# A two-layer mixture of experts: the second layer's weight loads moved from SyncE's queue behind the first layer to ScalarE's queue in its last eight blocks

**Profile.** How to read it: one execution, slowest core, us unless ns; L and a number is a source line. 1 busy time by engine, 2 the same in 40 slices (tenths; PEclk the granted TensorE clock), 3 DMA queues, 4 the chain that set the end, 5 groups by cost and what they waited for, 6 DMA issues and landing times. The chain is left out here.

```text
span 2829.4 us, 79248 instructions
## 1 busy us (share of the span) xinstructions
PE 2594.8 (92%) x21956; PEld 2249.1 (79%) x21957; DVE 1625.4 (57%) x5409; ACT 1154.8 (41%) x2740; POOL 756.6 (27%) x715
## 2 busy tenths in 40 slices
PE   7877635999999999999999949999999999999997
PEld 4555435888888888888888838888888888888886
DVE  6877433777878778787778733333333333333332
ACT  1544544545544445454544413333333333333332
POOL 0688740222222222222222211111111111111111
PEclk9988856999999999999999969999999999999999
DMA  6543454122222222222221171111111111111110
GB/s 261 198 165 129 155 190 144 47 75 79 86 84 87 75 77 75 74 75 73 82 75 57 57 285 46 47 48 49 46 50 45 50 46 48 45 52 45 48 45 18
DMA packets 95434, 242.86 MB, mean 86 GB/s; under 512 B 17469, under 2 KB 35401, under 8 KB 88656
## 3 DMA queue, kind: packets, MB, share of 16 engines
q1 hardware_dynamic: 63968, 161.47, 17.5%
q0 software_dynamic: 29040, 75.94, 7.5%
q10 hardware_dynamic: 2304, 4.23, 0.4%
HBM read 144.14 MB, written 101.24 MB: 87 GB/s over the span
## 5 line engine op out<-in xcount | busy, mean ns | idle before, releaser
L1357 PE MATMUL m_y_ps<-wall,m_h 128*128 x9888 | 1132.9, 275 | 6.9 <-ACT m_h L1423 3.3
L1333 PE MATMUL m_h_ps<-m_xT,wall 128*128 128x256 f16 x9888 | 1117.5, 273 | 6.7 <-issue 3.4
L1357 PEld LDWEIGHTS m_y_ps<-wall,m_h 128*128 128x128 f16 x9888 | 962.0, 98 | 142.3 <-issue 13.1
L1333 PEld LDWEIGHTS m_h_ps<-m_xT,wall 128*128 x9888 | 969.2, 98 | 122.7 <-issue 7.9
L1423 ACT ACTIVATE m_h<-m_h_ps 128x512 f16<-128x512 f32 x824 | 483.7, 598 | 866.9 <-PE m_h_ps L1333 864.1
L1530 DVE SCALAR_TENSOR_TENSOR m_h<-m_h_ps,m_h 128x512 f16<-128x512 f32 x824 | 550.7, 689 | 373.9 <-ACT m_h L1423 362.0
L1706 POOL DMA_INDIRECT rows<-m_xout,m_dest x206 | 233.8, 1135 | 850.8 <-DVE m_xout L1614 817.4
L1706 POOL DMA_INDIRECT out<-m_xout,m_dest x206 | 200.3, 972 | 961.4 <-ACT m_xout L1431 928.1
L489 POOL DMA_INDIRECT rows<-rowbuf,dest x192 | 242.6, 1263 | 167.0 <-ACT rowbuf L532 115.2
L1442 ACT ACTIVATE m_sq<-m_y_ps 128x256 f32<-128x256 f32 x206 | 77.0, 379 | 355.7 <-PE m_y_ps L1357 355.7
L1431 ACT ACTIVATE m_xout<-m_y_ps,m_sc 128x256 f32<-128x256 f32 x412 | 172.3, 471 | 120.5 <-DVE m_sc L1566 109.2
(11 more groups left out here) (218 smaller groups left out, 1688.3 us busy)
## 6 DMA issues: line engine op xcount, KB each, us to landing
m_xin<-rows SPq DMA_DIRECT2D x206, 258.0 KB, 2.6
wall<-in_x_fold SPq DMA_DIRECT2D x16, 1536.0 KB, 7.7
m_wf<-in_moe_w SPq DMA_DIRECT2D x32, 512.0 KB, 5.7
w_parts<-m_wparts SPq DMA_DIRECT2D x16, 1024.0 KB, 8.5
wall<-w_parts SPq DMA_DIRECT2D x16, 1024.0 KB, 14.6
wall<-in_moe_w SPq DMA_DIRECT2D x20, 512.0 KB, 6.6
w2t<-in_w_turned SPq DMA_DIRECT2D x16, 512.0 KB, 3.5
rows<-zrow ACTq DMA_DIRECT2D x16, 258.0 KB, 8.0
```

Of the source, the lines that this page charges most:

```text
L1333: last = t.matmul(h_ps[:, f // 2, f % 2, :], w[:, wp, c, f * P:(f + 1) * P], xT[:, par, xp, c, :], start=(n == 0), stop=(n == 3 * KC - 1))
L1357: last = t.matmul(y_ps[:, r, 0:cols], h[:, par, hp, f, r * P:(r + 1) * P], w[:, wp, f, 0:cols], start=(n == 0), stop=(n == 3 * FC - 1))
```

**Old kernel.**

| | us |
|---|---|
| three runs, median | 2834.62 (2832.5 to 2835.73) |
| the profiled execution | 2831.34 |
| its span | 2829.4 |
| TensorE busy | 2594.8 (92%) |
| VectorE / ScalarE / GpSimd busy | 1625.4 / 1154.8 / 756.6 |

**Task.**

```
X = np.fft.fft(np.fft.fft(x, axis=1), axis=2).real.reshape(24576, 256)
...
expert_idx = np.argmax(logits, axis=1)      # layer 1: x @ w_gate
...                                         # layer 2: cosine with expert_emb, divided by tau
for e in range(E):
    mask = expert_idx == e
    h = np.maximum(x[mask] @ w1[e], 0.0)
    out[mask] = gate_w[mask, None] * (h @ w2[e])
```

**Patch.** Each expert gets a semaphore of its own for its weights. In layer one, ScalarE issues the load of w1 of expert e once the up of block 95 + e is done, and of w2 of expert e once the down of that block is done, each between its own activations. An expert's count of blocks in the table is now at least one, so that block 95 + e or an earlier one is the last of expert e. TensorE, in layer two, waits for expert e's weights ahead of block e (e from 0 to 7), and no longer for all sixteen loads ahead of block 0. Of the pad writes, experts 0 to 3 move to SyncE's queue, 4 to 7 stay on ScalarE's. To address single blocks, the last twelve-block group and the last steps of ScalarE's layer one, and blocks 2 to 7 of TensorE's layer two, stand outside loops. The arithmetic of the blocks stays.

```diff
--- before.py
+++ after.py
@@ -195,7 +195,7 @@
         enT = sb("enT", [P, KC, E])
 
         wall = sb("wall", [P, E, WEXP], F16)
-        w_ready = [sem(f"w_ready{l}") for l in range(2)]
+        w_ready = [sem(f"w_ready{e}") for e in range(E)]
         k = dict(small=small, ident=ident, tri=tri, ones=ones, ones_f=ones_f, zrow=zrow, wscale=wscale, winv=winv,
                  base=base, tau_b=tau_b, blocks=blocks, enT=enT, wall=wall, w_ready=w_ready,
                  tb=tb, tbi=tbi, bt=bt)
@@ -213,11 +213,11 @@
     eng.sem_inc(passed)
 
 
-def load_parts(sp, k, layer, w1_parts, w2_parts, e, q):
+def load_parts(eng, k, w1_parts, w2_parts, e, q):
 
     c0, src = ((0, w1_parts), (2 * KC * F, w2_parts))[q]
-    src = src[layer][e]
-    sp.dma_start(k["wall"][:, e, c0:c0 + src.shape[-1]], src).then_inc(k["w_ready"][layer], 16)
+    src = src[1][e]
+    eng.dma_start(k["wall"][:, e, c0:c0 + src.shape[-1]], src).then_inc(k["w_ready"][e], 16)
 
 
 def load_weight(sp, t, dst, q, done):
...
@@ -1142,7 +1143,7 @@
     cnti = k["tbi"]
     ch.step(v.tensor_scalar(cnti[:, 2, :], bs, 1.0, None, ALU.add))
     ch.step(v.tensor_tensor(cnt, bs, small[:, 18:18 + E], ALU.subtract))
-    ch.step(v.tensor_scalar(cnti[:, 0, :], cnt, float(BLK - 1), None, ALU.add))
+    ch.step(v.tensor_scalar(cnti[:, 0, :], cnt, 1.0, float(BLK - 1), ALU.max, ALU.add))
     ch.step(v.tensor_scalar(cnti[:, 1, :], cnti[:, 0, :], BLK.bit_length() - 1, None, ALU.logical_shift_right))
     ch.step(v.tensor_copy(nb, cnti[:, 1, :]))
     ch.step(v.tensor_tensor_scan(end, k["ones_f"][:, 0:E], nb, 0.0, ALU.mult, ALU.add))
@@ -1167,10 +1168,10 @@
     return last
 
 
-def pad_rows(eng, k, rows, done):
-
-
-    for e in range(E):
+def pad_rows(eng, k, rows, done, experts=range(E)):
+
+
+    for e in experts:
         first = eng.value_load(k["tbi"][0:1, 2, e:e + 1], min_val=0, max_val=E * CAP)
         eng.dma_start(rows[bass.ds(first, BLK)].rearrange("(p h) c -> p (h c)", h=2),
                       k["zrow"][:].rearrange("p h c -> p (h c)")).then_inc(done, 16)
@@ -1217,7 +1218,7 @@
         "tail_in", "tail_out", "tail_end", "ep", "scale", "rows_out", "sumsq", "root", "fac", "exp", "cnt", "tri",
         "pos", "ready", "sc0", "sc1", "pool_passed",
         "w_in0", "w_in1", "w_sumsq", "w_all", "w_scale", "w_hi", "w_lo", "w_out", "dvW", "winv",
-        "table", "table_ps", "pad_out")}
+        "table", "table_ps", "pad_out", "pad_out_sp")}
     EP = 22 if first_layer else 1
 
     def at(tensor_slice, idx):
@@ -1291,14 +1292,9 @@
                     load(2 * j + (rest + 1), 1)
             load(NB - 1, 0)
             if first_layer:
-                sp.wait_ge(sm["w_out"], 16 * 2 * E)
-
-                sp.wait_ge(sm["h_done"], 4 * NB)
-                for e in range(E):
-                    load_parts(sp, k, 1, w1_parts, w2_parts, e, 0)
-                sp.wait_ge(sm["y_done"], NB)
-                for e in range(E):
-                    load_parts(sp, k, 1, w1_parts, w2_parts, e, 1)
+                sp.wait_ge(sm["table"], 1)
+                pad_rows(sp, k, rows[1], sm["pad_out_sp"], range(E // 2))
+                sp.wait_ge(sm["pad_out_sp"], 16 * (E // 2))
 
         @block.tensor
         def _(pe):
@@ -1376,11 +1372,16 @@
                 turn(b + 1, 1 - par, m)
                 down(b - 1, 1 - par, n)
 
+            def weights_in(b):
+
+                if not first_layer and b < E:
+                    pe.wait_ge(w_ready[b], 32)
+
             turn(0, 0, 0)
-            if not first_layer:
-                pe.wait_ge(w_ready[layer], 16 * 2 * E)
+            weights_in(0)
             up(0, 0)
             turn(1, 1, 0)
+            weights_in(1)
             up(1, 1)
             turn(2, 0, 1)
             down(0, 0)
@@ -1393,9 +1394,12 @@
                 for b in range(2 * E * STEPS + 5, NB - 1):
                     block(b, b % 2, (b + 1) // 2)
             else:
-                with pe.Fori(0, (NB - 3) // 2) as j:
+                for b in range(2, E):
+                    weights_in(b)
+                    block(b, b % 2, (b + 1) // 2)
+                with pe.Fori(0, (NB - 1 - E) // 2) as j:
                     for i in range(2):
-                        block(2 * j + (2 + i), i, j + (1 + i))
+                        block(2 * j + (E + i), i, j + (E // 2 + i))
             up(NB - 1, 0)
             counts(NB - 3)
             down(NB - 2, 1)
@@ -1447,8 +1451,21 @@
                     s.activation(rt[:, 5, r, :], rt[:, 0, r, :], ACT.Exp, scale=sc[:, 9, r:r + 1],
                                  accum_out=sc[:, 10, r:r + 1]).then_inc(sm["exp"], 1)
 
+            def next_w1(e):
+
+                act.wait_ge(sm["h_done"], 4 * (NB - E + e + 1))
+                load_parts(act, k, w1_parts, w2_parts, e, 0)
+
+            def next_w2(e):
+
+                act.wait_ge(sm["y_done"], NB - E + e + 1)
+                if e == E - 1:
+                    act.wait_ge(sm["w_out"], 16 * 2 * E)
+                load_parts(act, k, w1_parts, w2_parts, e, 1)
+
             def step(b, par, m, up=True, turn=True, ep=True):
 
+                reload = first_layer and isinstance(b, int)
                 if ep and first_layer:
                     squares(b - 2)
                 for i in range(4):
@@ -1456,8 +1473,12 @@
                         h_part(b, par, i)
                     if i == 0 and ep:
                         rows_part(b - 2, par, m - 1)
+                if reload and b - 2 >= NB - E:
+                    next_w2(b - 2 - (NB - E))
                 if turn:
                     x_part(b + 1, 1 - par)
+                if reload and NB - E <= b < NB:
+                    next_w1(b - (NB - E))
                 if ep and first_layer:
                     exps(b - 2)
 
@@ -1486,21 +1507,23 @@
                         weight(e, i)
 
                 group(0)
-                with act.Fori(1, E) as e:
+                with act.Fori(1, E - 1) as e:
                     group(e)
-                rest = E * GROUP + 4
+                group(E - 1)
+                for b in range(E * GROUP + 4, NB - 1):
+                    step(b, b % 2, b // 2)
             else:
                 rest = 4
-            with act.Fori(0, (NB - 1 - rest) // 2) as j:
-                step(2 * j + rest, 0, j + rest // 2)
-                step(2 * j + (rest + 1), 1, j + rest // 2)
+                with act.Fori(0, (NB - 1 - rest) // 2) as j:
+                    step(2 * j + rest, 0, j + rest // 2)
+                    step(2 * j + (rest + 1), 1, j + rest // 2)
             step(NB - 1, 0, NB // 2, turn=False)
             step(NB, 1, NB // 2, up=False, turn=False)
             step(NB + 1, 0, NB // 2 + 1, up=False, turn=False)
             if first_layer:
                 act.wait_ge(sm["table"], 1)
-                pad_rows(act, k, rows[1], sm["pad_out"])
-                act.wait_ge(sm["pad_out"], 16 * E)
+                pad_rows(act, k, rows[1], sm["pad_out"], range(E // 2, E))
+                act.wait_ge(sm["pad_out"], 16 * (E // 2))
 
         @block.vector
         def _(dve):
```

**Outcome.** New time over old: 0.9969, so close to no change.

| | before | after |
|---|---|---|
| median, us | 2836.68 (2832.5 to 2838.14, 8 runs) | 2827.11 (2824.09 to 2829.41, 8 runs) |
| the profiled execution, its span | 2831.34, 2829.4 | 2825.41, 2823.5 |

The ratio is 0.9969, 95% interval 0.9959 to 0.998: 9.6 us less, where 15 were forecast from 2834.62.

A forecast was written before the change was run, and what follows sets the result against it. The prediction took DMA bandwidth to bound the joint of the layers, with pad writes behind sixteen 1 MB weight loads. An earlier next input load saves 15 us: 2834.6 - 15 = 2819.6; expected 2819.5 us, range 2814 to 2827.

The forecast's parts named there:

- 15 were forecast from 2834.62: At the joint of the layers: second layer's input load issued near 1665.5, not 1680.86, so 15 us go, giving 2819.6.
- that the pads' landing opens layer two: Between the layers: pads issued by near 1660, landed at 1662.5 to 1668, next input load at 1665.4 to 1670.9.
- the 2.9 us: Between the layers: time from the end of transfers (1678) to the next input load's issue (1680.86), claimed to stay.
- the 2.5 reckoned for the landing: Pad writes at the end of layer one: landing in 2.5 to 8.0 us, 2.5 being the quickest before.
- That the pads, on two queues, are issued in half the time: Pad writes at the end of layer one: issue shrinks from 7.61 to about 3.8 us, an estimate by halves.
- That the last eight blocks lose nothing: Layer one's last eight blocks: no cost from 2 MB more per block of some 11 us, 190 GB/s.
- The strongest way to slower: Last eight blocks: input loads and scatters queue behind 1 MB transfers, 2.5 us each, 20 in all, 2840 us; slower 0.04.
- the forecast's fourteen: Last eight blocks of layer one: fourteen of sixteen weight loads spread under TensorE's work, last expert's w2 behind the last block.
- That the clock at the start of layer two stays cold: Start of layer two: the cold clock stays, since TensorE still idles about 9 us.
- the 9 forecast: TensorE at the start of the second layer: still idle about 9 us, where it stood idle 24.31 us before.
- the range that was given: Whole kernel's time: 2814 to 2827 us, around an expected 2819.5 us.

**Why the prediction had the direction and the cause right, and the size wrong.**

**The main cause.** Before the change sixteen weight loads of 1 MB kept the DMA engines full (418 GB/s over the window from 1648 to 1676) until 1678, and the pad writes, for which ScalarE waits ahead of the barrier, landed behind them, up to 16.6 us after their issue; the second layer's first load went out 32.3 us after layer one's last down. With the loads moved under the last eight blocks it goes out after 22.0 us, and the stretch from the last down to layer two's first up falls from 37.5 to 27.3 us. That is the measured gain of 9.6 us (2836.7 to 2827.1 us). With the loads moved and the pad writes left on one queue the same stretch was 25.8 us: the moved loads alone bring it. The window of the kernel before (length, busy of PE, PEld, DVE, ACT and POOL, granted clock, DMA share, GB/s):

```profile
1648.00:1676.00 28.00, 1.82 (x12) 0.74 (x9) 7.49 (x45) 2.35 (x10) 2.72 (x3) 0.58 1.02 418
```

The Trainium skill, "DMA: Bandwidth & Descriptors", section "Where 436 GB/s comes from", puts the ceiling of a core's ports at 435 GB/s; the trace agrees, as this window lies just below it.

**The step that failed: that the pads' landing opens layer two.** The forecast took the issue and the landing of the pads, added the 2.9 us that had passed before from the end of the transfers to the next load, and so had that load at 1665.5, 16.9 us after the last down. It left out GpSimd's way to the barrier: the last scatter, its landing (13.3 us after the last down) and a DRAIN of 7.7 us (an instruction that each engine's sequencer runs ahead of the barrier), the same in both kernels. Before the change it ended at 1671.6 and was hidden, since ScalarE came at 1679.9. Now it ends last, at 21.0 us after the last down, 5.2 us behind the next engine, and the load went out at 22.0. Without the DRAIN the load went out 16.5 us after the last down and the kernel took 2818.6 us, 0.9943 of the time before. So the DRAIN, a term that the forecast did not have, cost 5.5 us at the load, which covers the gap between the 15 us forecast and the 9.6 measured. In the kernel before, to take the DRAIN away shortened nothing (38.3 us against 37.5), so it is this change that exposed it.

**The rest of the sum came out by luck.** Without the DRAIN the forecast's 16.9 us meet the 16.5 measured, but its terms do not. The issue of the pad writes took 4.55 us there in place of 3.8, and from its end to the arrival of SyncE, which waits for its pads, passed 3.4 us in place of the 2.5 reckoned for the landing; the 2.5 was that of the quickest pad writes of the whole run, between the layers they took 3.1 to 4.1 here. Against that, the load followed the last arrival by 1.1 us and not by 2.9: of those 2.9 us 1.9 had been the pads' own landing (1678 to ScalarE's arrival at 1679.9), which the forecast had counted already.

**That the pads, on two queues, are issued in half the time.** Mis-sized, and turned round in its effect. They took 4.56 us and not 3.8. With the DRAIN in place their own end no longer mattered, but with both queues writing the last block's scatters landed in 3.9 us and not 2.7, which put the DRAIN off: the stretch was 27.3 us with two queues and 25.8 with one. Only with the DRAIN gone did two queues gain, 1.8 us (22.0 against 23.8). Each of these stretches is that of one execution; the later landing came out in both pairs of kernels (3.9 against 2.7 us, and 3.7 against 2.6 without the DRAIN). Why the scatter lands later was not taken apart. The Trainium skill has, in "DMA: Bandwidth & Descriptors", section "Queues, rings and completion order", that a completion count lands only behind all earlier writes of that DMA engine, of other queues too; by that rule the trace agrees, with the 1.2 us, but no run here tells it from a plain sharing of bandwidth.

**That the last eight blocks lose nothing.** Right. From the up of block 95 to that of block 102 it was 78.64 us before and 78.83 after, at 201 GB/s in place of 54. The strongest way to slower, 2.5 us lost in each of these blocks, did not happen. Fifteen of the sixteen loads, and not the forecast's fourteen, were issued ahead of the last down.

**That the clock at the start of layer two stays cold.** Right. The first 48 up matmuls took 7.20 us before and 7.36 after, against 5.41 a block later in both; at the end of both idle stretches (from 1654 before, from 1658 after) the granted clock was 0.50, the lower of its two levels, 1.2 GHz. A shorter wait did not save it: without the DRAIN TensorE idled 8.75 us ahead of the transposes, close to the 9 forecast, and the first up took 7.77 us.

**The measured time.** It lies just outside the range that was given, 2827.11 against an upper end of 2827. The kernel before took 2836.68 us over eight runs, 2.1 more than the median of three from which the forecast counted; it is the gain, 9.6 us against 15, that shows the miss. The range allowed for late pads, and for no other engine ahead of the barrier.

**What to carry to other kernels.**

A barrier opens with its last engine, so ahead of a change that removes one bound, list when every engine arrives there and what it does until then, the sequencers' own instructions too: the second of that list is what the gain ends at. Here it was an instruction of 7.7 us that stands in no busy column and in no wait of the profile before. Work that is moved off the end and under busy matmuls can be free, but what is made faster beside the new bound (here the pad writes) can push it back.

**What the runs showed of the hardware that was not expected.**

- GpSimd's DRAIN took 7726 to 7735 ns at both block ends of every kernel that had it, with its scatters already landed and awaited. Without it layer two's first load went out 5.5 us earlier.
- The last two scatters of layer one landed in 3.5 to 4.2 us while pads went out on two queues, and in 2.5 to 2.8 us with one, both with the weight loads moved.
- TensorE stayed 74.83 us of 75 busy while 201 GB/s moved beside it.
